# Turned probabilities kept whole in fp32, and value products in fp32 on the two column halves of TensorE

### Which function is being tuned?

```python
mask = q_assign[:, :, :, None] == k_assign[:, :, None, :]
scores = scale * np.matmul(q, k.transpose(0, 1, 3, 2))
scores = np.where(mask, scores, -1000000000.0)
scores = scores - np.max(scores, axis=-1, keepdims=True)
attn = np.exp(scores)
attn = attn / (np.sum(attn, axis=-1, keepdims=True) + 1e-09)
return np.matmul(attn, v).astype(np.float32)
```

### What was edited?

The low part of the turned probabilities is gone. ScalarE copies the first bank of turned blocks (three of the six) to SBUF in plain fp32 and VectorE copies the second, each on its own. GpSimd copies v once instead of splitting it in two. The value matmuls take fp32 operands with 64 stationary columns: an even key block writes PSUM rows 0 to 63 and an odd one rows 64 to 127, over the same 384 streamed columns. The later matmul that adds the two halves of rows is untouched.

```diff
-                pool.tensor_tensor(v_parts[h][:, :, 0, :], vals[h][:],
-                                   zeros[:, 0:QT * D].rearrange("p (t d) -> p t d", t=QT), ALU.add).then_inc(s_vhi, 1)
-                pool.wait_ge(s_vhi, head + 1)
-                pool.tensor_tensor(v_parts[h][:, :, 1, :], vals[h][:], v_parts[h][:, :, 0, :].bitcast(F32),
-                                   ALU.subtract).then_inc(s_vsp, 1)
+                pool.tensor_tensor(v_rows[h][:], vals[h][:],
+                                   zeros[:, 0:QT * D].rearrange("p (t d) -> p t d", t=QT), ALU.add).then_inc(s_vsp, 1)
...
                 for kt in range(2 * part, 2 * part + 2):
-                    for n, probsT in enumerate((probsT_hi, probsT_lo)):
-                        mm = pe.matmul(pv_bank[:, 0:HALF], v_parts[h][:, kt].rearrange("p s d -> p (s d)"),
-                                       probsT[:, g % 2, kt, :], start=(kt == 0 and n == 0),
-                                       stop=(kt == QT - 1 and n == 1))
+                    half = kt % 2
+                    mm = pe.matmul(pv_bank[half * D:(half + 1) * D, 0:HALF], v_rows[h][:, kt, :],
+                                   probsT[:, g % 2, kt, :], start=(part == 0), stop=(part == 2))
...
                     for bank in range(2):
-                        pe.wait_ge(s_ptl, 2 * (SLOTS * u + i) + bank + 1)
+                        if bank == 0:
+                            pe.wait_ge(s_pta, SLOTS * u + i + 1)
+                        else:
+                            pe.wait_ge(s_ptd, SLOTS * u + i + 1)
...
                 act.wait_ge(s_negmax, n + 1)
+                if not isinstance(n, int) or n >= 2:
+                    act.wait_ge(s_ptp, 2 * n - 2)
...
-                    for bank in range(2):
-                        act.wait_ge(s_ptp, 2 * (SLOTS * u + i) + bank + 1)
-                        act.copy(probsT_hi[:, (i // HT) % 2, bank * HT:(bank + 1) * HT,
-                                           (i % HT) * P:(i % HT + 1) * P],
-                                 pt_bank[:, bank, 0:HALF].rearrange("p (k q) -> p k q", k=HT)
-                                 ).then_inc(s_pth, 1)
+                    act.wait_ge(s_ptp, 2 * (SLOTS * u + i) + 1)
+                    act.copy(probsT[:, (i // HT) % 2, 0:HT, (i % HT) * P:(i % HT + 1) * P],
+                             pt_bank[:, 0, 0:HALF].rearrange("p (k q) -> p k q", k=HT)).then_inc(s_pta, 1)
...
-                    for bank in range(2):
-                        dve.wait_ge(s_pth, 2 * (SLOTS * u + i) + bank + 1)
-                        at = (slice(None), g % 2, slice(bank * HT, (bank + 1) * HT),
-                              slice((i % HT) * P, (i % HT + 1) * P))
-                        dve.tensor_tensor(probsT_lo[at], pt_bank[:, bank, 0:HALF].rearrange("p (k q) -> p k q", k=HT),
-                                          probsT_hi[at].bitcast(F32), ALU.subtract).then_inc(s_ptl, 1)
+                    dve.wait_ge(s_pv, 4 * u + g + 1)
+                    dve.wait_ge(s_ptp, 2 * (SLOTS * u + i) + 2)
+                    dve.tensor_copy(probsT[:, g % 2, HT:QT, (i % HT) * P:(i % HT + 1) * P],
+                                    pt_bank[:, 1, 0:HALF].rearrange("p (k q) -> p k q", k=HT)).then_inc(s_ptd, 1)
```

More of the change, by code:

```diff
@@ L184, in cluster_attention_moe_ffn @@
         vals = [sb(f"vals{h}", [P, QT, D], at=attn) for h in range(2)]
-        v_parts = [sb(f"v_parts{h}", [P, QT, 2, D], F32R, at=attn) for h in range(2)]
+        v_rows = [sb(f"v_rows{h}", [P, QT, D], at=attn) for h in range(2)]
         qkT = sb("qkT", [P, S], at=attn)
@@ L192, in cluster_attention_moe_ffn @@
         probs = sb("probs", [P, 2, S], at=attn)
-        probsT_hi = sb("probsT_hi", [P, 2, QT, HALF], F32R, at=attn)
-        probsT_lo = sb("probsT_lo", [P, 2, QT, HALF], F32R, at=attn)
+        probsT = sb("probsT", [P, 2, QT, HALF], at=attn)
         outT = [sb(f"outT{h}", [P, S], at=attn) for h in range(2)]
@@ L252, in cluster_attention_moe_ffn @@
         s_ptp = sem("probsT_in_psum")
-        s_pth = sem("probsT_high_ready")
-        s_ptl = sem("probsT_low_ready")
+        s_pta = sem("probsT_copied_by_act")
+        s_ptd = sem("probsT_copied_by_dve")
         s_top = sem("qkT_high_ready")
         s_dup = sem("qkT_high_doubled")
-        s_vsp = sem("v_parts_ready")
-        s_vhi = sem("v_high_ready")
+        s_vsp = sem("v_rows_ready")
         s_fold = sem("fold_ready")
@@ L546, in _, with copy_v @@
                                zeros[:, 0:1].unsqueeze(2).to_broadcast([P, H, D]), ALU.add).then_inc(s_fold, 1)
-            def split_v(h, head, count):
+            def copy_v(h, head, count):
                 pool.wait_ge(s_v[h], 16 * (count + 1))
@@ L582, in _ @@
             double_high(0, 0)
-            split_v(0, 0, 0)
+            copy_v(0, 0, 0)
             def pair(u, last):
                 double_high(1, 2 * u + 1)
-                split_v(1, 2 * u + 1, u)
+                copy_v(1, 2 * u + 1, u)
                 if not isinstance(u, int) or u:
@@ L591, in pair @@
                     double_high(0, 2 * u + 2)
-                    split_v(0, 2 * u + 2, u + 1)
+                    copy_v(0, 2 * u + 2, u + 1)
                 add_logits(0, u)
@@ L752, in half_outputs @@
                 if part == 0:
-                    pe.wait_ge(s_ptl, 2 * (SLOTS * u + HT * (g + 1)) + 2)
+                    pe.wait_ge(s_pta, SLOTS * u + HT * (g + 1) + 1)
+                    pe.wait_ge(s_ptd, SLOTS * u + HT * (g + 1) + 1)
                     pe.wait_ge(s_vsp, 2 * u + g // 2 + 1)
@@ L1169, in _ @@
                 ins.then_inc(s_cblk, 1)
-            dve.sem_inc(s_ptl, 2)
+            dve.sem_inc(s_pta, 1)
+            dve.sem_inc(s_ptd, 1)
             dve.sem_inc(s_outT, 1)
```

### Where does the old version spend its time?

The page is one execution under the profiler, slowest core; times in us unless marked ns, Lnnn a source line. Parts: engine busy times, 40 slices in busy tenths (PEclk is TensorE's granted clock), DMA queues, the critical chain, the costliest instruction groups (busy, mean ns, idle before and its releaser), DMA issues.

```text
span 986.2 us, 17893 instructions
## 1 busy us (share of the span) xinstructions
PE 885.7 (90%) x5873; PEld 805.5 (82%) x5873; DVE 621.5 (63%) x1041; ACT 494.4 (50%) x905; POOL 162.4 (16%) x176
## 2 busy tenths in 40 slices
PE   4888998999989817999999999999993899999998
PEld 3777887888878707898898989999882899999997
DVE  3788888888888784866767667576765424223322
ACT  2767676767667523755646565575654112011111
POOL 2223322232223111101111020111101211011000
PEclk9999999999999957999999999999997899999999
DMA  6112122132110046986878778697765120121000
GB/s 133 35 33 61 45 56 48 32 72 56 32 48 1 31 137 220 341 281 228 296 229 272 246 246 280 222 302 225 244 248 181 44 65 24 40 64 43 21 22 22
DMA packets 132206, 128.78 MB, mean 131 GB/s; under 512 B 58064, under 2 KB 103248, under 8 KB 132176
## 3 DMA queue, kind: packets, MB, share of 16 engines
q1 hardware_dynamic: 125488, 105.84, 34.8%
q0 software_dynamic: 6688, 22.55, 6.9%
HBM read 113.95 MB, written 14.42 MB: 130 GB/s over the span
## 4 chain that ended last, share of the span: by engine, by line
PE 74%; DVE 13%; issue 6%; ACT 3%; DMA 2%; POOL 1%; DVEq 0%; SPq 0%; ACTq 0%; POOLq 0%
PE ps L794 17%; PE ps L796 17%; PE ps L795 17%; PE ps L737 5%; PE ps L711 5%; PE ps L694 2%; PE ps L674 2%; DVE probsT_lo L1268 2%; PE ps L685 2%; PE ps L701 1%; PE ps L703 1%; PE ps L671 1%; DVE w_lo L1393 1%; PE ps L787 1%; DVE q_hl L1192 1%
## 5 line engine op out<-in xcount | busy, mean ns | idle before, releaser
L1393 DVE TENSOR_TENSOR w_lo<-raw,w_hi 128x1024 fp32r<-128x1024 f32 x152 | 182.2, 1223 | 73.1 <-ACT w_hi L1024 72.8
L1024 ACT CAST w_hi<-raw 128x1024 fp32r<-128x1024 f32 x152 | 155.5, 1051 | 49.8 <-PE ps L796 49.8
L794 PE MATMUL ps<-xT_hi,ffn_w_hi 128*128 128x256 f32 x432 | 123.3, 285 | 3.5 <-DVE xT_lo L1493 1.8
L795 PE MATMUL ps<-xT_lo,ffn_w_hi 128*128 128x256 f32 x432 | 122.8, 284 | 0.0
L796 PE MATMUL ps<-xT_hi,ffn_w_lo 128*128 128x256 f32 x432 | 122.7, 284 | 0.0
L794 PE MATMUL ps<-xT_hi,w_hi 128*128 128x256 f32 x384 | 109.9, 286 | 1.9 <-DVE xT_lo L1401 1.9
L796 PE MATMUL ps<-xT_hi,w_lo 128*128 128x256 f32 x384 | 109.7, 286 | 0.0
L795 PE MATMUL ps<-xT_lo,w_hi 128*128 128x256 f32 x384 | 109.7, 286 | 0.0
L1246 DVE TENSOR_REDUCE negmax<-ps 128x1 f32<-128x768 f32 x96 | 91.5, 954 | 25.7 <-PE ps L703 18.5
L1268 DVE TENSOR_TENSOR probsT_lo<-ps,probsT_hi 128x384 fp32r<-128x384 f32 x192 | 97.5, 549 | 10.1 <-ACT probsT_hi L991 9.3
L794 PE MATMUL ps<-w_hi,hT_hi 128*128 128x512 f32 x248 | 98.9, 399 | 2.8 <-DVE hT_lo L1451 2.8
(11 more groups left out here) (176 smaller groups left out, 1813.5 us busy)
## 6 DMA issues: line engine op xcount, KB each, us to landing
raw<-in_moe_w SPq DMA_DIRECT2D x152, 512.0 KB, 4.6
qk<-in_q SPq DMA_DIRECT2D x32, 192.0 KB, 2.9
expert_out<-y_sb POOLq DMA_DIRECT2D x12, 512.0 KB, 3.6
f_raw<-in_ffn_w SPq DMA_DIRECT2D x3, 1536.0 KB, 11.5
qk<-in_k SPq DMA_DIRECT2D x16, 192.0 KB, 3.3
vals<-in_v SPq DMA_DIRECT2D x16, 192.0 KB, 3.2
x<-x_pair SPq DMA_DIRECT2D x8, 384.0 KB, 3.1
out<-y_sb SPq DMA_DIRECT2D x6, 512.0 KB, 2.8
```

The costliest lines, as they stand in the source:

```text
L794: pe.matmul(dst, a_hi, b_hi, start=first, stop=False)
L795: pe.matmul(dst, a_hi, b_lo, start=False, stop=False)
L1024: act.copy(w_part(0, c), raw[:, c, :]).then_inc(s_split_a, 1)
L1393: dve.tensor_tensor(w_part(1, c), raw[:, c, :], w_part(0, c).bitcast(F32), ALU.subtract).then_inc(s_split_d, 1)
```

### What were the times without the change?

| What | Value |
|---|---|
| Median of three runs | 989.12 us |
| Profiled execution, its own time | 988.54 us |
| Span of its profile | 986.2 us |
| Mean granted TensorE clock | 0.971 |
| TensorE busy (matmul) | 885.7 us, 90% |
| VectorE busy | 621.5 us, 63% |
| ScalarE busy | 494.4 us, 50% |
| GpSimd busy | 162.4 us, 16% |
| Chain that ended last | PE 74%, DVE 13%, issue 6%, ACT 3% |

### What was predicted before the run?

The prediction took TensorE to bound the attention loop. Products costing 0.3 us more a slot, minus 0.22 us won by freed copies, gave about 0.08 us times 96 slots, 7 us slower: 996 us, range 966 to 1,032 us.

### Did it help?

The kernel needs nearly the same time, 0.25% more.

The changed kernel took 990.83 us as the median of 20 runs (989.11 to 995.29), the kernel before 989.06 us (986.26 to 991.37, 20 runs). The ratio is 1.0025, 95% interval 1.0015 to 1.0034: slower by about 0.25%, some 2 us. The profiled execution of the changed kernel has a span of 990.1 us.

A forecast was written before the change was run, and what follows sets the result against it.

The forecast's parts named there:

- TensorE sets the pace: Attention loop: TensorE is busy 40.55 of 45 us, VectorE 36.72, ScalarE 32.22, so TensorE's work bounds it.
- The freed copies win 0.2 to 0.25 us a slot: Attention slots: removing a cast and a VectorE pass wins most of TensorE's idle time, at most 0.33 us a slot.
- The price of a copy: VectorE in each slot: a copy was assumed to cost about what the subtraction did, 549 ns.
- The products cost 0.3 us a slot: Value products: two fp32 matmuls with partly overlapping column halves take about 1.0 us, against 0.71 us for four fp32r passes.
- rival with halves fully side by side: Value products cost no more than 0.71 us, copies remove most TensorE idle time: about 966 us; faster by over 0.5%: 0.38.
- The upper price of one fp32 instruction, 0.42 us: Value products: estimate for 384 streamed columns, from growth of 106 to 148 ns between 32 and 80; at least 0.18.
- near 1,030 us: Value products: kernel time claimed if the column halves do not overlap at all.
- The sum: Attention slots: 0.3 us more for products minus 0.22 won by copies, about 0.08 us times 96, 7 us slower.
- The sign: Whole kernel: slower; chances 0.48 slower by over 0.5%, 0.14 within 0.5%, 0.38 faster by over 0.5%.

### Why was the prediction wrong in size: two terms that cancel, both taken too large?

**The main cause.** The change is two changes of about 13 us with opposite signs. With the single copies kept and the products put back to four passes in fp32r, the rounded format of before, the kernel took 975.2 us (ratio 0.9864); with the fp32 products on the two column halves kept and the old cast and subtraction put back it took 1000.29 us (ratio 1.0127); with both 990.83 us (ratio 1.0025). The freed copies gave TensorE 13 us, and its own new work took them back. The product of the two ratios is 0.9989, so the two do not quite add up: the products cost some 3 us more once the copies are freed.

The attention stage shows it without the rest of the program, from the first cluster product to the first step of the gate, in one traced execution of each kernel. It has 96 slots, a slot being 128 query rows of one head; a head is six slots.

| Kernel | stage us | against before | rest of the span us | one head us |
|---|---|---|---|---|
| before | 343.49 - 10.61 = 332.88 | | 642.7 | 20.03 |
| copies alone | 329.94 - 10.29 = 319.65 | -13.2 | 642.8 | 19.11 |
| products alone | 355.38 - 10.12 = 345.26 | +12.4 | 642.3 | 20.85 |
| both (the change) | 345.09 - 9.69 = 335.40 | +2.5 | 645.0 | 20.10 |

The rest of the span is the same but for 2.7 us, and longest in the traced execution of the changed kernel; no code differs there.

**TensorE sets the pace: right.** The prediction took attention to be bound by TensorE's own work plus some waits. With the copies alone the time fell by 13 us, with TensorE's products alone it rose by 12. A rival, that a recurrence outside both parts sets the head period, would have left both at 989 us.

**The freed copies win 0.2 to 0.25 us a slot: right in kind, too large.** The price of a copy held: 551 ns on VectorE, where the subtraction took 549. But the copies alone win 13.2 us over 96 slots, 0.14 us a slot; with the new products in place 345.26 - 335.40 = 9.9 us, 0.10 a slot. The prediction took most of TensorE's idle time, 4.45 of 45 us, as winnable. But some of those waits do not hang on the copies: behind each cluster product the chain runs for 4 us over VectorE (four cluster steps of 0.36 or 0.37 us, a row maximum of 0.95, one copy, the low part of q of 0.52), and this stretch stays with the copies alone.

**The products cost 0.3 us a slot: this step failed most.** They cost 0.13 us a slot alone (12.4 us over 96), and 0.16 on top of the copies (335.40 - 319.65 = 15.8 us). The prediction assumed that the column halves overlap only in part and that four passes take about 1.0 us. In fact they overlap pair by pair: two matmuls start at 203.00 us and two at 203.38, and the four passes take 0.80 us, where the old ones took 0.71. With both key blocks on one half they took 1.43 us, and the kernel 1052.31 us. The prediction's rival with halves fully side by side had the overlap right, but its 966 us did not follow: the passes still cost 0.09 us more than the old ones, and the copies won less.

**Two readings behind that price.** The upper price of one fp32 instruction, 0.42 us, came from a growth of 106 to 148 ns between 32 and 80 streamed columns. The 148 ns are those of an output turn behind a gap, 0.89 us for six instructions; right behind the products the same six took 0.63 us before the change, 105 ns each, so that growth is not shown. Measured at 384 columns, one took 0.32 us (1.29 us for four over all 128 columns). And "near 1,030 us" without any overlap does not follow from the prediction's own 0.7 to 1.7 us for four passes, whose upper end, less the copies' 0.22 us, gives about 1,063 us; without overlap the kernel took 1052.31 us.

**A cost that the sum did not have.** The first full-width step (over all 128 columns) behind the divided products is about 0.19 us longer: a score matmul takes 0.37 us for 0.18, a cluster product 1.47 for 1.27, an output turn 0.82 for 0.63. With all 128 columns in use for the same fp32 products the score matmul behind them took 0.18 us again. In the changed kernel its weight load starts 0.60 us after the last one ended, when the products are all but done, and not under the last product as before. The Trainium skill, "TensorEngine Tiling (Array Packing)", section "Key Properties", says that tiles can load weights and multiply in parallel, and that a change of tiling mode drains TensorE. The trace agrees with both: four passes in 0.80 us for 1.43, and about 0.19 us at the way out.

**Why 0.09 plus 0.19 us comes to 0.16.** Summed over the chain of one head, TensorE holds 14.01 us with the copies alone and 15.01 us with the products added, and the head period grows by the same 1.0 us (19.11 to 20.10), 0.16 a slot. The products bring 0.49 of it, over five of six slots (4.00 for 3.51), cluster products 0.20, scores 0.16, output turns 0.12. In the sixth slot the products run under VectorE's cluster steps and cost nothing. Where the next step is the turning of q or k, it took hardly longer than behind the fp32r products, 0.47 us for 0.44, though behind fp32 products over all 128 columns it took 0.34.

**The sum.** A forecast of 996 us stood on 0.30 minus 0.22, that is 0.08 us a slot; the stage grew by 2.5 us, 0.026 a slot. The direction was right, and the measured 990.83 us lies within the range of 966 to 1,032 us, but the size was off by a factor of about three to four: 7 us slower was forecast, 2 measured. The sign is partly luck: with the passes at their measured 0.09 us and the copies at 0.10 to 0.14, the prediction's two terms would have come out even or slightly faster, and the cost that it did not have tipped the sum. The difference of two terms of 20 to 30 us each, taken from estimates that were good to a factor of two, could not carry a statement of 7 us.

### What carries over to other kernels?

When a change takes work off the helpers of the engine that sets the pace and gives that engine more work, price the two parts apart and try each part alone; here the half that only freed the helpers gave 1.4%, and the other half took it back. Count what follows a divided array as well as what runs in it, and read that engine's idle time slot by slot: only the waits that hang on the freed step can be won.

### What did the runs show of the hardware that was not expected?

- fp32 matmuls on the two column halves ran side by side in full pairs: four passes of 384 columns took 0.80 us, against 1.43 us on one half and 1.29 us over all 128 columns.
- At a granted clock of 1.00 an fp32 pass of 384 columns took 0.32 us (1.29 over four) where an fp32r pass took 0.18 us (0.71 over four); each fp32 matmul shows as two instructions.
- The first step over all 128 columns behind products on the column halves was 0.19 us longer, also with both blocks on one half (0.38 us for a score matmul of 0.18). Its weight load began at 203.80 us, with the products ending at 203.87; behind products over all 128 columns it began 0.48 us before their end.
